# Second experts of a three-stage kernel: two steps of 128 features in one PSUM bank

### What is the reference?

```python
def _moe2_ref(x, w_gate, w1, w2):
    ...
    for e in range(E):
        mask = expert_idx == e
        ...
        xe = x[mask]
        h = np.maximum(xe @ w1[e], 0.0)
        ye = h @ w2[e]
        out[mask] = gate_w[mask, None] * ye
```

### Which lines change?

In the second experts a pair of steps (`g`, features 2g and 2g+1) takes the place of one step. `hP`, `hh` and `hl` are 512 columns wide instead of 256, still four of each; `hP` now fills its PSUM bank. ScalarE's relu and VectorE's low part run once for a pair, TensorE does twelve matmuls up, then twelve down, and all semaphores count pairs. It still runs three ahead, now three pairs. VectorE's sixteen squares are spread over three gaps (5, 5, 6) instead of seven (2 or 3 in each).

```diff
@@ -1725,6 +1725,7 @@
 
     m = "m2_"
     AHEAD = 4
+    PAIRS = FC // 2
     with ExitStack() as ctx:
         sb = lambda n, s, d=F32: ctx.enter_context(nc.sbuf_tensor(m + n, s, d))
         ps = lambda n, s, d=F32: ctx.enter_context(nc.psum_tensor(m + n, s, d))
@@ -1733,13 +1734,13 @@
         idx = sb("idx", [P, T2], I32)
         xh = c.xh[0][:, :, 0:C2]
         xl = c.xl[0][:, :, 0:C2]
-        hh = [sb(f"hh{b}", [P, C2], F32R) for b in range(AHEAD)]
-        hl = [sb(f"hl{b}", [P, C2], F32R) for b in range(AHEAD)]
+        hh = [sb(f"hh{b}", [P, 2 * C2], F32R) for b in range(AHEAD)]
+        hl = [sb(f"hl{b}", [P, 2 * C2], F32R) for b in range(AHEAD)]
         rows = sb("rows", [P, T2, D])
         meta = sb("meta", [P, (B2 + 3) * T2, 2])
         gate = sb("gate", [P, T2])
         dest = sb("dest", [P, T2], I32)
-        hP = [ps(f"hP{b}", [P, CH])[:, 0:C2] for b in range(AHEAD)]
+        hP = [ps(f"hP{b}", [P, 2 * C2]) for b in range(AHEAD)]
         yP = [ps(f"yP{k}", [P, CH])[:, 0:D] for k in range(T2)]
         passed = sem("passed")
         raw = sem("raw")
@@ -1824,7 +1825,7 @@
                 if e + 1 < E:
                     pool.wait_ge(raw, 32 * (e + 1))
                     if e > 0:
-                        pool.wait_ge(h_used, FC * first + AHEAD)
+                        pool.wait_ge(h_used, PAIRS * first + AHEAD)
                         alone(pool, passed)
                     split_up(pool, c, (e + 1) % 2, split, 4 * (e + 1))
                 pass_on(first + 1, first=e == 0)
@@ -1841,39 +1842,41 @@
 
         @block.tensor
         def _(pe):
-            def up(i, b, f):
-
-                pe.wait_ge(hl_ready, FC * i + f + 1)
-                if f == 0:
+            def up(i, b, g):
+
+                pe.wait_ge(hl_ready, PAIRS * i + g + 1)
+                if g == 0:
                     pe.wait_ge(xh_ready, DH * i + DH)
                 terms = [(s, x, d) for s, x in ((0, xh), (1, xh), (0, xl)) for d in range(DH)]
-                for q, (s, x, d) in enumerate(terms):
-                    if f == 0 and q == 2 * DH:
-                        pe.wait_ge(xl_ready, DH * i + DH)
-                    mm = pe.matmul(hP[f % AHEAD], c.w1_s[b][s][:, d, f * P:(f + 1) * P], x[:, d, :],
-                                   start=(q == 0), stop=(q == len(terms) - 1))
+                for f in (2 * g, 2 * g + 1):
+                    for q, (s, x, d) in enumerate(terms):
+                        if f == 0 and q == 2 * DH:
+                            pe.wait_ge(xl_ready, DH * i + DH)
+                        mm = pe.matmul(hP[g % AHEAD][:, f % 2 * C2:(f % 2 + 1) * C2], c.w1_s[b][s][:, d, f * P:(f + 1) * P],
+                                       x[:, d, :], start=(q == 0), stop=(q == len(terms) - 1))
                 mm.then_inc(h_made, 1)
 
-            def down(i, b, f):
-                if f == 0:
+            def down(i, b, g):
+                if g == 0:
                     pe.wait_ge(rows_a, i + 1)
                     pe.wait_ge(rows_b, i + 1)
-                pe.wait_ge(hl_ready, FC * i + f + 1 + AHEAD)
-                for q, (s, h) in enumerate(((0, hh), (1, hh), (0, hl))):
-                    for k in range(T2):
-                        mm = pe.matmul(yP[k], h[f % AHEAD][:, k * P:(k + 1) * P], c.w2_s[b][s][:, f, 0:D],
-                                       start=(f == 0 and q == 0), stop=(f == FC - 1 and q == 2))
+                pe.wait_ge(hl_ready, PAIRS * i + g + 1 + AHEAD)
+                for f in (2 * g, 2 * g + 1):
+                    for q, (s, h) in enumerate(((0, hh), (1, hh), (0, hl))):
+                        for k in range(T2):
+                            mm = pe.matmul(yP[k], h[g % AHEAD][:, f % 2 * C2 + k * P:f % 2 * C2 + (k + 1) * P],
+                                           c.w2_s[b][s][:, f, 0:D], start=(f == 0 and q == 0), stop=(f == FC - 1 and q == 2))
                 mm.then_inc(h_used, 1)
 
             def compute(i, b):
                 lag = AHEAD - 1
-                for f in range(lag):
-                    up(i, b, f)
-                for f in range(lag, FC):
-                    down(i, b, f - lag)
-                    up(i, b, f)
-                for f in range(FC - lag, FC):
-                    down(i, b, f)
+                for g in range(lag):
+                    up(i, b, g)
+                for g in range(lag, PAIRS):
+                    down(i, b, g - lag)
+                    up(i, b, g)
+                for g in range(PAIRS - lag, PAIRS):
+                    down(i, b, g)
 
             pe.sem_inc(h_used, AHEAD)
             first, end = blocks_of(pe, 0)
@@ -1892,10 +1895,10 @@
                 act.wait_ge(x_turned, i)
                 act.copy(xh[:, d, :], xT[:, d, :]).then_inc(xh_ready, 1)
 
-            def relu(i, f):
-                act.wait_ge(h_made, FC * i + f + 1)
-                act.wait_ge(h_used, FC * i + f + 1)
-                act.activation(hh[f % AHEAD][:], hP[f % AHEAD], ACT.Relu).then_inc(hh_ready, 1)
+            def relu(i, g):
+                act.wait_ge(h_made, PAIRS * i + g + 1)
+                act.wait_ge(h_used, PAIRS * i + g + 1)
+                act.activation(hh[g % AHEAD][:], hP[g % AHEAD][:], ACT.Relu).then_inc(hh_ready, 1)
 
             def keep_meta(i):
                 act.wait_ge(gathered, 16 * T2 * (i + 1))
@@ -1915,7 +1918,7 @@
             def hand(i):
                 act.wait_ge(rows_free, i + 1)
                 act.wait_ge(gate_ready, i + 1)
-                act.wait_ge(h_used, FC * (i + 1) + AHEAD)
+                act.wait_ge(h_used, PAIRS * (i + 1) + AHEAD)
                 act.activation(rows[:, 0, :], yP[0], ACT.Copy, scale=gate[:, 0:1]).then_inc(rows_a, 1)
                 act.activation(rows[:, 1, :], yP[1], ACT.Copy, scale=gate[:, 1:2]).then_inc(rows_b, 1)
 
@@ -1927,9 +1930,9 @@
             act.sem_inc(xh_ready, DH)
             total_blocks = all_blocks(act)
             with act.Fori(0, total_blocks) as i:
-                for f in range(FC):
-                    relu(i, f)
-                    if f == 4:
+                for g in range(PAIRS):
+                    relu(i, g)
+                    if g == 2:
                         gates(i)
                 for d in range(DH):
                     high_half(i + 1, d)
@@ -1956,10 +1959,10 @@
                 dve.wait_ge(xh_ready, DH * i + d + 1)
                 dve.tensor_tensor(xl[:, d, :], xT[:, d, :], xh[:, d, :].bitcast(F32), ALU.subtract).then_inc(xl_ready, 1)
 
-            def low(i, f):
-                dve.wait_ge(hh_ready, FC * i + f + 1)
-                dve.scalar_tensor_tensor(out=hl[f % AHEAD][:], in0=hP[f % AHEAD], scalar=0.0,
-                                         in1=hh[f % AHEAD][:].bitcast(F32), op0=ALU.max,
+            def low(i, g):
+                dve.wait_ge(hh_ready, PAIRS * i + g + 1)
+                dve.scalar_tensor_tensor(out=hl[g % AHEAD][:], in0=hP[g % AHEAD][:], scalar=0.0,
+                                         in1=hh[g % AHEAD][:].bitcast(F32), op0=ALU.max,
                                          op1=ALU.subtract).then_inc(hl_ready, 1)
 
             def destinations(i):
@@ -1973,10 +1976,10 @@
             dve.sem_inc(xl_ready, DH)
             total_blocks = all_blocks(dve)
             with dve.Fori(0, total_blocks) as i:
-                for f in range(FC):
-                    low(i, f)
-                    if f < FC - 1:
-                        turn(i + 1, SQUARES[f * len(SQUARES) // (FC - 1):(f + 1) * len(SQUARES) // (FC - 1)])
+                for g in range(PAIRS):
+                    low(i, g)
+                    if g < PAIRS - 1:
+                        turn(i + 1, SQUARES[g * len(SQUARES) // (PAIRS - 1):(g + 1) * len(SQUARES) // (PAIRS - 1)])
                 for d in range(DH):
                     low_half(i + 1, d)
                 destinations(i)
```

### What did one profiled run look like?

The page is one execution under the profiler, slowest core; times in us unless marked ns, Lnnn a source line. Parts: engine busy times, 40 slices in busy tenths (PEclk is TensorE's granted clock), DMA queues, the critical chain, the costliest instruction groups (busy, mean ns, idle before and its releaser), DMA issues. The chain is left out here.

```text
span 2315.6 us, 52346 instructions
## 1 busy us (share of the span) xinstructions
PE 2186.5 (94%) x17708; PEld 2071.5 (89%) x17708; DVE 1744.9 (75%) x4605; ACT 902.9 (39%) x2195; POOL 977.0 (42%) x1119
## 2 busy tenths in 40 slices
PE   8973899999999999999999599999999999999998
PEld 8972789898888989889999499999999999999998
DVE  9987786778778677877444477777777778778776
ACT  5541233242423324243333144444444444444444
POOL 7570343343334334333333353644444536336333
PEclk9995899999999999999999799999999999999999
DMA  8887021211212121122121221212121211211111
GB/s 283 290 284 255 28 78 42 74 42 41 75 37 79 41 75 43 41 74 74 48 81 40 80 78 45 78 42 77 40 82 45 82 45 58 67 46 45 43 45 41
DMA packets 86291, 183.28 MB, mean 79 GB/s; under 512 B 14350, under 2 KB 50961, under 8 KB 86162
## 3 DMA queue, kind: packets, MB, share of 16 engines
q0 software_dynamic: 31968, 85.85, 11.8%
q1 hardware_dynamic: 49170, 90.73, 11.5%
q10 hardware_dynamic: 5024, 4.98, 0.6%
HBM read 119.21 MB, written 64.13 MB: 79 GB/s over the span
## 5 line engine op out<-in xcount | busy, mean ns | idle before, releaser
L1898 ACT ACTIVATE m_hh<-m_hP 128x256 fp32r<-128x256 f32 x664 | 253.4, 384 | 493.5 <-PE m_hP L1853 492.5
L1950 DVE STREAM_TRANSPOSE m_xT<-m_xr 32x128 f32<-32x128 f32 x1328 | 401.3, 302 | 25.7
L1175 ACT ACTIVATE m_hh<-m_hP 128x512 fp32r<-128x512 f32 (+1 forms) x320 | 189.6, 593 | 577.9 <-PE m_hP L1037 575.8
L1961 DVE SCALAR_TENSOR_TENSOR m_hl<-m_hP,m_hh 128x256 fp32r<-128x256 f32 x664 | 281.8, 424 | 174.3 <-ACT m_hh L1898 161.8
L1486 DVE SCALAR_TENSOR_TENSOR m_hl<-m_hP,m_hh 128x512 fp32r<-128x512 f32 (+1 forms) x320 | 218.2, 682 | 257.6 <-ACT m_hh L1175 254.0
L892 POOL DMA_INDIRECT y_rows<-spare,m_dest x164 | 181.9, 1109 | 501.9 <-DVE m_dest L1526 399.9
L1795 POOL DMA_INDIRECT xg<-y_rows,m_idx x170 | 167.5, 985 | 98.0 <-POOL m_idx L1791 70.9
L882 POOL DMA_INDIRECT spare<-h_rows,m_idx x164 | 184.4, 1124 | 54.8 <-issue 37.5
L1806 POOL DMA_INDIRECT out_dram<-m_rows,m_dest x166 | 166.7, 1004 | 57.9 <-issue 57.9
L1791 POOL COPY m_idx<-rows_i 128x2 int32 (+1 forms) x85 | 15.5, 182 | 375.7 <-ACT m_xr L1907 352.7
L1853 PE MATMUL m_hP<-xh,w_0h 128*128 128x256 f32 x656 | 132.9, 284 | 12.1 <-ACTq L1927 9.9
(11 more groups left out here) (314 smaller groups left out, 5766.4 us busy)
## 6 DMA issues: line engine op xcount, KB each, us to landing
spare<-in_moe_w_dram SPq DMA_DIRECT2D x32, 1024.0 KB, 6.6
f_in<-in_f_logit_dram SPq DMA_DIRECT2D x39, 512.0 KB, 4.9
x_in<-in_x_dram SPq DMA_DIRECT2D x39, 512.0 KB, 4.7
h_rows<-kept SPq DMA_DIRECT2D x16, 512.0 KB, 7.3
h_rows<-spare SPq DMA_DIRECT2D x14, 512.0 KB, 5.4
h_rows<-rows ACTq DMA_DIRECT2D x9, 512.0 KB, 6.0
xg<-y_rows,m_idx POOLq DMA_INDIRECT x170
out_dram<-m_rows,m_dest POOLq DMA_INDIRECT x166, 2.4
```

The lines of the kernel that those rows point to most:

```text
L1175: act.activation(hh[f % 2][:, tokens(i)], hP[f % 2][:, tokens(i)], ACT.Relu).then_inc(hh_ready, 1)
L1898: act.activation(hh[f % AHEAD][:], hP[f % AHEAD], ACT.Relu).then_inc(hh_ready, 1)
L1950: t = dve.transpose(tokens_of, rows_of)
L1961: dve.scalar_tensor_tensor(out=hl[f % AHEAD][:], in0=hP[f % AHEAD], scalar=0.0, in1=hh[f % AHEAD][:].bitcast(F32), op0=ALU.max, op1=ALU.su ...
```

### How long did it take before?

| | |
|---|---|
| time, median of 3 (lowest, highest) | 2317.45 us (2317.35, 2323.32) |
| time of the profiled execution | 2317.62 us |
| its span | 2315.6 us |
| mean granted TensorE clock | 0.972 |
| busy over the span: PE, DVE, ACT, POOL | 94%, 75%, 39%, 42% |
| first and last matmul of the second experts | 1329.8 us, 2304.8 us |
| blocks run in the second experts (664 steps of relu, 8 a block) | 83 |
| 1580 to 1600 us: PE matmuls, granted clock | 136, 0.91 |
| 1840 to 1860 us: PE matmuls, granted clock | 172, 1.00 |

### Did it help?

| | before | changed |
|---|---|---|
| median of 20 runs | 2317.68 us | 2321.53 us |
| lowest, highest | 2314.9, 2323.32 | 2318.8, 2326.29 |
| span of the profiled execution | 2315.6 us | 2319.9 us |
| first matmul of the second experts to the start of their last, with 0.12 us for that one | 975.1 us | 979.0 us |

The forecast was 2324 us in a range of 2304 to 2340; it gave its largest chance, 0.47, to slower by over 0.3%, which did not come.

The account below looks back on a forecast made before the run. The prediction took TensorE, working without a break in the second experts, to bound the kernel; 19 us of added waits less 12 us removed at experts' starts gave 2324 us, with 2304 to 2340 in 8 of 10 cases.

Parts of the forecast that it names:

- slower by over 0.3%: Whole kernel: its time rises by over 0.3%; chance 0.47, against 0.28 within 0.3% and 0.25 faster by over 0.3%.
- The matmuls cost what they cost: Second experts: all 96 matmuls of a block stay as they are, 11.3 us a block, so only waits can move.
- The wide relu 0.6 us, the wide low part 0.68, transposes 0.30: Second experts: expected times of one relu and one low part on 512 columns, and of one transpose.
- The last low part at 10.0 to 10.2 us into the block, TensorE wanting it at 9.9, a pause of 0.1 to 0.3 us: Second experts' blocks: TensorE waits 0.1 to 0.3 us for the last low part before its last down pair.
- Times 83 blocks, likeliest 19 us: Second experts: the wait before the last down pair, over 83 blocks, adds 8 to 25 us, likeliest 19.
- 9 us of the 11.7 in waits go, and 3 of the clock with them, 12 in all: Where an expert begins: longer run-ahead removes some 9 of 11.7 us of low-part waits and 3 us of lower clock.
- The sum, 19 less 12: Whole kernel: 19 us added by waits in the blocks, 12 us removed at experts' starts, giving 2324 us.
- The way to the other side: Second experts: transposes and low parts run without gaps, last down pair hardly waits, only the starts' gain remains: 2306 us.

### Why was the prediction right in kind, and where its sum was off?

The cause of the measured outcome is a pause of TensorE in every block of the second experts. With relu and low part merged, VectorE's chain (a first low part that can start only after two steps of projection, then four low parts of 0.69 us and sixteen transposes of 0.30 us without a gap) ends after TensorE wants the last low part. A block of 256 tokens takes 11.66 us instead of 11.37. With the transposes spread 4, 4, 4, 4, so that four stand behind the last low part, and all else as in the change, a block took 11.41 us and the kernel 2307.75 us, where the change has 2321.53. Against that pause stands a gain of 9.8 us over the first four blocks of five experts, where one hand-off of results comes late, because TensorE runs 4.3 us ahead instead of 2.1 and the clock no longer falls behind its wait; the two nearly cancel, and 3.9 us of loss are left in the second experts.

- **The matmuls cost what they cost.** Held nearly. A block without any pause was expected to stay at 11.3 to 11.4 us; it was 11.37 before and 11.40 to 11.41 in each kernel with the longer run-ahead. A long run of up projections goes at 0.720 us for six, the same six between down steps at 0.71.
- **The wide relu 0.6 us, the wide low part 0.68, transposes 0.30.** Held: 598, 691 and 302 ns. The Trainium skill, "VectorE: DVE Perf Modes", in its section on the TRN2 errata, says that the latency of SBUF stands between instructions, so that a large tile pays it once and small ones each time. This case's traces agree as far as the low part's one input from SBUF goes (its other is in PSUM): doubling the columns took it from 424 to 691 ns, not to 848. That saved VectorE 52 us in total, none of it on the path.
- **The last low part at 10.0 to 10.2 us into the block, TensorE wanting it at 9.9, a pause of 0.1 to 0.3 us.** Held. The low part was ready 10.07 us in, TensorE would have started at 9.99. (The terms of the sum, 2.2 and 7.6 us and six gaps of 0.02 to 0.04, give 9.9 to 10.0; the gaps took 0.26 us in all.) The block grew by 0.29 us: 0.13 before the first two matmuls of the last down pair, 0.11 before the next two, and the rest the slower run of up projections.
- **Times 83 blocks, likeliest 19 us.** This is the term that was mis-sized. Merging relu and low part cost 16.1 us: with the same order of projections and nothing merged the second experts took 962.9 us, with the change 979.0. A block paid a little more than the 0.23 us behind the 19 (11.66 us against 11.41), but only 63 of the 83 blocks paid it. In the other 20 the pause was free, because there a hand-off of results comes 37.1 to 37.8 us after the expert's first matmul, with blocks of 11.37, 11.41 or 11.66 us: GpSimd's split of the next weights and a scatter that took 4.4 to 5.6 us to land instead of 2.4 set that time, and not TensorE. A block's loss must be multiplied by the blocks in which TensorE is what sets the pace. Against the kernel before, the 63 blocks lost 13.6 us, as the longer run-ahead gave some 2.5 us back in them: six blocks at the change of experts, 12.2 to 12.4 us before, were 12.0 to 12.2, and a wait of 0.9 us in the fourth block of all went.
- **9 us of the 11.7 in waits go, and 3 of the clock with them, 12 in all.** The total was near: with the run-ahead alone, and nothing merged, the second experts fell from 975.1 to 962.8 us, 12.3. The parts and the place were not, so the near total is luck. The waits do not stand where an expert begins but in its fourth block. For the low part they fell from 11.7 to 4.8 us, 6.9 and not 9. The clock was far more than 3: behind each of five waits of 1.9 to 2.5 us it stood at the lower level (0.50) for 3.2 to 3.4 us, 16.9 us in all, which by arithmetic is 8.4 us of matmul time; in the changed kernel the granted clock stays at 1.00 there. And as the hand-off came only 0.1 to 0.4 us earlier, what was gained lies behind it: from the hand-off to the end of its block 12.4 to 12.5 us passed before and 10.7 to 10.8 after, 8.5 us over the five, out of the 9.8 by which the first four blocks of these experts fell (249.8 to 240.0 us). That is the size of the clock's part. The shorter waits gave little more, because behind the hand-off TensorE now waits for VectorE, 1.0 us ahead of the last down pair. That the clock is what pays is arithmetic; no run kept it up with a run-ahead of three steps. With the run-ahead alone these 20 blocks took 239.9 us, which ties the gain to the run-ahead.
- **The sum, 19 less 12.** By cause it came to 16.1 less 12.3, by place to 13.6 in 63 blocks less 9.8 in 20. The total of 2324 us lay 2.5 above the median of 2321.53: 2.9 us too much for the merge, with a second term that was right only by luck. Slower by over 0.3%, the case given the largest chance, was not met: the loss is 0.17%.
- **The way to the other side.** It was told as transposes and low parts with no gap between them. They did run with hardly any gap, and it did not help; what would have turned the sign is another place for four of the transposes.

The expectations for the four experiments were too low for the same reason. With the transposes placed 5, 5, 5, 1 and 4, 4, 4, 4 behind the four low parts the kernel was to take 2295 to 2300 and 2291 to 2296 us and took 2312.19 and 2307.75; with the longer run-ahead and nothing merged it was to take 2296 to 2301 and took 2308.36 (two by two) and 2304.76 (in turn). They counted those 20 blocks as if TensorE set their pace: at 11.4 us a block they would be 228 us, and no kernel was below 239.9.

### What carries over to other kernels?

Merging two instructions into one saves their fixed part and delays the first result by half of the merged work; on an engine that also does other work between them, place that other work by when the last merged result is wanted, and compare the end of the chain with that time. A longer run-ahead is worth having without the merge: alone it gave 12 us of 2317, and an idle time of 1.9 to 2.5 us that it took away had cost some 1.7 us more in the clock behind it. And multiply a cost per block only by the blocks in which the stopped engine sets the pace; the same hand-off time in kernels of different block lengths shows where it does not.

### What did the runs show of the hardware that was not expected?

- One VectorE instruction slows down beside GpSimd's work and its neighbours do not. The low half of the tokens (`xl`, both inputs in SBUF) takes 424 ns alone. Beside GpSimd's split of the weights (line 579, a subtraction of 781 ns in the mean) 24 of its 166 instructions are slower, with a median of 960 ns and 1028 for the longest. In the same stretches the low part of `hP`, which reads PSUM and SBUF, stays at 424 ns and the transposes at 303. In a block of the changed kernel that starts at 2099.87 us `xl` has 1.69 us for its two instructions, where 0.75 to 0.76 is usual. With one of the sixteen transposes put behind the last low part TensorE waits for `xl` nine times, 3.0 us in all, each time in the second or third block of an expert, where GpSimd splits; that the slowed instructions are the cause is argued from that, not tried by itself. The Trainium skill, "SBUF — State Buffer", in its section on the two separate sides, says that VectorE and GpSimd share a pair of ports as an exclusive lock, and that a VectorE instruction with two SBUF inputs contends for it with a GpSimd instruction that reads SBUF. The trace agrees: 960 ns against 424 with two inputs in SBUF, 424 beside the split and away from it with one of them in PSUM.
- Six matmuls up take 0.720 us inside a run of several up steps and 0.71 between down steps, with the same shapes and clock. What makes the difference was not tried.
- The two matmuls behind a pause of 0.13 to 0.14 us start 0.34 to 0.35 us before the next two, instead of 0.24, in each of 49 blocks: a wait of this length costs nearly twice as much.
- A scatter from GpSimd of 128 rows, 2.4 us from issue to landing in the median, took 4.4 to 5.6 us in the 12 cases of the kernel before that ran beside a load of an expert's weights, at most 3.3 elsewhere, and 2.4 to 2.5 in the same place of the seventh expert, beside which none is loaded. What slows it was not tried.
